# A mixture-of-experts stage: groups of 256 tokens with the up product turned, against blocks of 128 tokens with a transpose of h

## The chip, the cores and the metric

The kernel runs on one core of one Trainium2 chip. The metric is the device time of one execution in microseconds (us). The kernel before took 906.23 us, the median of 3 runs (905.14 to 906.29). The profile is of one more execution.

## The reference

Three stages follow each other: an attention with a state (4 x 8 heads, 768 positions, head size 48), a dense two-layer product (384 to 2048 to 384, leaky ReLU), and the stage that is changed, a choice of one expert for each of N = 3072 tokens (D = 384, E = 8 experts, F = 1024):

```python
logits = x @ w_gate + modality_bias[modality_id]
e_idx = np.argmax(logits, axis=1)
probs = softmax(logits); gate_w = probs[np.arange(N), e_idx]
for e in range(E):
    mask = e_idx == e
    if not mask.any():
        continue
    h = np.maximum(x[mask] @ w1[e], 0.0)          # 384 -> 1024
    out[mask] = gate_w[mask, None] * (h @ w2[e])  # 1024 -> 384
```

The modality bias is large beside the product with x, so only a few experts get tokens: as many as a modality prefers, and a few stray ones.

## The kernel before

All products are made from float32 numbers split in two: `a_hi` is `a` rounded to float32r, `a_lo` the rest, and a product is three matmuls (hi by hi, hi by lo, lo by hi) that add into the same PSUM bank. ScalarE (ACT) makes the hi part, VectorE (DVE) the lo part.

While the second stage finishes a tile of 512 tokens, the kernel picks each token's expert, counts a rank within the expert and writes the token's number into a list of that expert in memory (`id_list`, 24 indirect DMAs of POOL, line 1038). Each row of x, with its gate weight, goes to `x2_rows`. The expert with the most tokens of the first five tiles goes first; its weights are loaded and split ahead of time. The other experts follow, found from a table that DVE works out when all tokens are ranked (`blocks_begin` to `block_table`, lines 1696 to 1748); each engine reads the table into registers and branches on it.

The expert stage then goes through blocks of 128 tokens, each of one expert; a block that its expert doesn't fill works on empty rows too. For a block, SP loads 128 token numbers (`load_ids`, line 879), POOL gathers their rows (`gather`, line 1046), and TensorE (PE) does four things, written in this order by `pe_block`:

- `block_up` (line 643): h = x w1, with the transposed x as the stationary operand and w1 as the moving one, 512 columns at a time: 2 halves x 3 parts of D x 3 matmuls = 18.
- `block_t` of the next block (line 630): 3 transposes of x into PSUM. ACT and DVE split the result (`split_xt`).
- `block_down` of the block before (line 672): 8 parts of F x 3 = 24 matmuls of 384 columns, transposed h stationary, w2 moving.
- `block_ht` (line 653): 8 transposes of h, which ACT (line 1360) and DVE (line 1911) have meanwhile brought to SBUF with the ReLU. Then `split_ht` (lines 1378 and 1924) makes hi and lo of the transposed h.

DVE multiplies the result by the gate weight (`gated`, line 1906), and POOL scatters the rows into the output (`scatter`, line 1082). So the down product runs one block behind the up product. x, its transposes and the output tiles have two buffers, picked by the block's parity; transposed h has one.

Weights of one expert lie in SBUF as hi and lo, and a raw copy of the next expert's beside them (`w1_raw`, `w2_raw`, 1.5 MB each). When a block begins another expert, ACT and DVE split the raw copy over the old weights (`change_w1`, `change_w2`), and SP then loads the raw weights of the expert after it (lines 873 and 876). Where there is none, `after` gives the number of some expert, and its weights are loaded all the same; SP waits for them at the end (line 1011).

The first blocks are written out one by one: blocks 0 and 1 consist of tokens that are listed before the last tile's are. Blocks 2 and 3 need the whole list, and SP loads their numbers after the offsets table (`at_rdy`); those of block 4 come behind the first two raw weight loads in SP's queue.

Of the kernel before, what the change touches and what calls it, by code (L numbers as in the profile page):

```python
# [14 lines left out]
P = 128  # L15
# [17 lines left out]
TW = 512  # L33
# [6 lines left out]
BLOCKS = TOKT + EXPERTS - 1  # L40
# [71 lines left out]
class Blk:  # L112
# [5 lines left out]
    def next(self, k=1):  # L118
        return Blk(self.i, self.d + k)


def build(nc, q, k, v, beta, moe_w_in, moe_w_out, modality_id, w_gate, modality_bias, w1, w2, out):
    with ExitStack() as ctx:
# [6 lines left out]
        xt_bank, h_bank, ht_bank, o_bank = (bank[5], bank[6]), (bank[7], bank[0]), (bank[1], bank[2]), (bank[3], bank[4])  # L130
# [51 lines left out]
        for i in range(2):  # L182
# [37 lines left out]
        xt_hi = [sb(f"xt_hi{i}", [P, KT, P], F32R) for i in range(2)]  # L220
        xt_lo = [sb(f"xt_lo{i}", [P, KT, P], F32R) for i in range(2)]
        xb = [sb(f"xb{i}", [P, ROW]) for i in range(2)]
        ids = [sb(f"ids{i}", [P, 2], I32) for i in range(2)]
        meta_id = [sb(f"meta_id{i}", [P, 1], I32) for i in range(2)]
        meta = [sb(f"meta{i}", [P, 1]) for i in range(2)]

        PAD_E = 4
        NBK = BLOCKS + 2
# [13 lines left out]
        stored = sb("stored", [1, 2])  # L242

        table = sb("table", [1, 7, NBK], I32)

        sb = Region(nc, after_constants)
        h_sb = sb("h_sb", [P, FE])
        ht_hi = sb("ht_hi", [P, KE, P], F32R)
        ht_lo = sb("ht_lo", [P, KE, P], F32R)
        o_sb = [sb(f"o_sb{i}", [P, DM]) for i in range(2)]  # L250
# [7 lines left out]
            "first1_in first2_in raw1_in raw2_in w1h0 w1h1 w1l0 w1l1 w2h0 w2h1 w2l0 w2l1 ids_in0 ids_in1 xb_in0 xb_in1 xt_mm xth xt_rdy m1_mm relu_a relu_d gather_go scatter_go loads_done ht_mm hth ht_rdy m2_half m2_mm o_rdy out_s0 out_s1 meta_rdy").split()}  # L258
# [65 lines left out]
        def first_without(engine, x):  # L324
            return engine.value_load(table[0:1, 5, bass.ds(x.n, 1)], min_val=0, max_val=1)
# [32 lines left out]

        def by_8(ap):
            return ap.rearrange("p (g t) -> p g t", g=8)  # L360
# [14 lines left out]
        def list_at(engine, x):  # L375
            return engine.value_load(table[0:1, 0, bass.ds(x.n, 1)], min_val=0, max_val=LIST - P)
# [20 lines left out]
        def _(pe):  # L397
# [226 lines left out]
            def block_t(x):  # L624
                b, par = x.n, x.par
                pe.wait_ge(xb_in[par], x.half * 16 + 16)
                if not early(b):
                    pe.wait_ge(s.xt_rdy, b - 1)
                for m in range(KT):
                    mm = pe.transpose(xt_bank[par][:, P * m:P * m + P], xb[par][:, P * m:P * m + P], ident[:])  # L630
                mm.then_inc(s.xt_mm, 1)

            def block_up(x, count=None):
                b, par = x.n, x.par
                count = expert_count(pe, x) if count is None else count
                pe.wait_ge(s.xt_rdy, b + 1)
                pe.wait_ge(s.relu_a, b)
                pe.wait_ge(s.relu_d, b)
                for h in range(2):
                    pe.wait_ge(w1l[h], count)  # L640
                    for m in range(KT):
                        for a, w in ((xt_hi, w1_hi), (xt_hi, w1_lo), (xt_lo, w1_hi)):
                            mm = pe.matmul(h_bank[h][:], a[par][:, m, :], w[:, m, 512 * h:512 * h + 512],  # L643
                                           start=(m == 0 and a is xt_hi and w is w1_hi), stop=(m == KT - 1 and a is xt_lo))
                    mm.then_inc(s.m1_mm, 1)

            def block_ht(b):
                pe.wait_ge(s.relu_a, b + 1)
                pe.wait_ge(s.relu_d, b + 1)
                pe.wait_ge(s.ht_rdy, b * 2)  # L650
                for h in range(2):
                    for m in range(4):
                        mm = pe.transpose(ht_bank[h][:, P * m:P * m + P], h_sb[:, 512 * h + P * m:512 * h + P * m + P],  # L653
                                          ident[:])
                    mm.then_inc(s.ht_mm, 1)

            def block_down(x, count=None, by_halves=False):
                b, par = x.n, x.par
                count = expert_count(pe, x) if count is None else count
                if not early(b, 1):  # L660
                    pe.wait_ge(s.o_rdy, b - 1)
                if not by_halves:
                    pe.wait_ge(w2l[0], count)
                    pe.wait_ge(w2l[1], count)
                    pe.wait_ge(s.ht_rdy, b * 2 + 2)
                for h in range(2):
                    if by_halves:
                        pe.wait_ge(w2l[h], count)
                        pe.wait_ge(s.ht_rdy, b * 2 + h + 1)
                    for m in range(KE // 2 * h, KE // 2 * (h + 1)):  # L670
                        for a, w in ((ht_hi, w2_hi), (ht_hi, w2_lo), (ht_lo, w2_hi)):
                            mm = pe.matmul(o_bank[par][:, 0:DM], a[:, m, :], w[:, m, :],  # L672
                                           start=(m == 0 and a is ht_hi and w is w2_hi), stop=(m == KE - 1 and a is ht_lo))
                    mm.then_inc((s.m2_half, s.m2_mm)[h], 1)

            def pe_block(x):
                block_up(x)
                block_t(x.next())
                block_down(x.next(-1))
                block_ht(x.n)  # L680

            def slot(n, f):
# [26 lines left out]
                if n == TT - 1 and f >= FT - 2:  # L709
                    if f == FT - 2:  # L710
                        for b in range(3):
                            pe.wait_ge(drained[b], turns.uses[b])
                    block_t(Blk(0, f - FT + 2))
# [71 lines left out]
            block_down(Blk(0, 0), 1)  # L785
            block_ht(1)
            block_down(Blk(0, 1), 1)
            block_t(Blk(0, 2))

            pe.wait_ge(s.tab_rdy, 1)  # L790
            block_up(Blk(0, 2))
            block_t(Blk(0, 3))
            block_ht(2)

            with pe.Fori(1, (TOKT - 1) // 2) as i:
                for d in (1, 2):
                    pe_block(Blk(i, d))

            def last_blocks(x):
                pe_block(x)  # L800
                with pe.If(first_without(pe, x.next()) > 0):
                    block_down(x, by_halves=True)
                if x.n < BLOCKS - 1:
                    with pe.If(has_tokens(pe, x.next()) > 0):
                        last_blocks(x.next())

            last_blocks(Blk(0, TOKT - 1))
# [3 lines left out]
        def _(sp):  # L811
# [66 lines left out]
            def load_ids(x, at):  # L878
                sp.dma_start(ids[x.par][:], id_list[bass.ds(at, P), :]).then_inc(ids_in[x.par], 16)
# [16 lines left out]
            def slot(n, f):  # L896
# [41 lines left out]
                if n == TT - 1 and f == 9:  # L938
                    sp.wait_ge(s.scat, 16 * SUB * (TT - 1))
                    for x in (Blk(0, 0), Blk(0, 1)):  # L940
                        load_ids(x, sp.value_load(first_i[0:1, 1 + x.n:2 + x.n], min_val=0, max_val=LIST - P))
# [38 lines left out]
            def sp_block(x):  # L980
# [3 lines left out]
                with sp.If(changes(sp, x) > 0):  # L984
# [4 lines left out]
            sp.wait_ge(s.scat, 16 * TOKT)  # L989
            sp.wait_ge(s.meta_rdy, 2)  # L990
            for x in (Blk(0, 2), Blk(0, 3)):
                load_ids(x, list_at(sp, x))
# [3 lines left out]
            sp_block(Blk(0, 2))  # L996
            with sp.Fori(1, (TOKT - 1) // 2) as i:
                for d in (1, 2):
                    sp_block(Blk(i, d))

            def last_blocks(x):
                sp_block(x)
                if x.n < BLOCKS - 1:
                    with sp.If(has_tokens(sp, x.next()) > 0):
                        last_blocks(x.next())

            last_blocks(Blk(0, TOKT - 1))
            loads = sp.value_load(table[0:1, 1, BLOCKS - 1:BLOCKS], min_val=1, max_val=EXPERTS)
            sp.wait_ge(s.raw1_in, loads * 16 + 16)
            sp.wait_ge(s.raw2_in, loads * 16 + 16)  # L1010
            sp.sem_inc(s.loads_done, 1)
            for par in range(2):
                count = sp.value_load(table[0:1, 6, par:par + 1], min_val=16 * (TOKT // 2), max_val=16 * (BLOCKS + 1) // 2)
                sp.wait_ge(out_s[par], count)
                sp.sem_inc(s.loads_done, 1)
                sp.wait_ge(xb_in[par], count + 16)
# [986 lines left out]
```

## Time and profile before

| what | value |
|---|---|
| median of 3 runs | 906.23 us (905.14 to 906.29) |
| the profiled execution, first to last instruction | 907.1 us |
| PE busy | 838.0 us (92%) |
| DVE, ACT, POOL busy | 566.8, 350.5, 95.0 us |
| PE's first matmul of block 0 | 646.75 us |
| start of PE's last matmul | 896.36 us |

The expert stage is the part from 646.75 us on, some 260 us. No time of the profiled execution is known other than its span. The page's share of busy time is an average over all three stages; what counts here is read from the chain of waits and the timelines of the expert stage.

### The profile page before, as it was taken

What the parts mean: (1) busy time and instruction counts of PE and PEld (TensorE: products, weight loads), DVE (VectorE), ACT (ScalarE), POOL (GpSimd) and SP (SyncE); (2) the same over time, 40 slices, a digit from 0 to 9 for tenths busy, and PEclk for the clock granted to TensorE, in tenths of its full rate; (3) what the DMA queues carried; (4) which work ended last, traced back from release to release, by engine and by line L of the source; (5) the groups of instructions that cost most, each with busy time, mean ns of one, the idle gap of its engine ahead of it and who ended that gap; (6) DMA issues with size and microseconds to landing.
All of it is one profiled execution on the core that took longest, in us unless ns stands there. A gap on an engine that the chain in (4) does not pass through costs nothing.

```text
span 907.1 us, 26035 instructions
## 1 busy us (share of the span) xinstructions
PE 838.0 (92%) x10528; PEld 741.2 (82%) x10529; DVE 566.8 (62%) x1600; ACT 350.5 (39%) x615; POOL 95.0 (10%) x99
## 2 busy tenths in 40 slices
PE   3676789999999999999999999999988999999994
PEld 3566668889888888888888888789877999999984
DVE  5969895888777877887688843354652333333343
ACT  4456136443644454345534443323411222222231
POOL 1000000000000200020001100210112222122222
PEclk9977799999999999999999999999999999999998
DMA  7944262256325551375134413436151111111104
GB/s 115 299 124 81 61 143 63 65 110 136 49 55 108 106 89 29 94 126 101 29 86 94 81 30 89 60 84 201 41 170 45 44 38 45 39 44 44 35 27 161
DMA packets 148686, 78.01 MB, mean 86 GB/s; under 512 B 112864, under 2 KB 144608, under 8 KB 148192
## 3 DMA queue, kind: packets, MB, share of 16 engines
q1 hardware_dynamic: 143632, 66.59, 33.4%
q0 software_dynamic: 4096, 9.48, 3.4%
q8 instruction: 78, 1.28, 0.6%
q10 hardware_dynamic: 848, 0.39, 0.2%
q14 instruction: 32, 0.26, 0.1%
HBM read 59.30 MB, written 13.21 MB: 80 GB/s over the span
## 4 chain that ended last, share of the span: by engine, by line
PE 75%; DVE 8%; DMA 5%; ACT 4%; issue 3%; SPq 3%; POOL 1%; DVEq 0%; ACTq 0%; POOLq 0%
PE bank L574 20%; PE bank L556 18%; PE bank L672 10%; PE bank L643 10%; PE bank L653 2%; PE bank L453 2%; PE bank L473 2%; PE bank L502 1%; PE bank L484 1%; PE bank L534 1%; ACT gram_d L1122 1%; PE bank L463 1%; PE bank L422 1%; PE bank L433 1%; DMA ids<-id_list 1%
## 5 line engine op out<-in xcount | busy, mean ns | idle before, releaser
L574 PE MATMUL bank<-wo_hi,g_hi 128*128 128x392 f32 x384 | 136.6, 356 | 5.9 <-DVE g_lo L1603 5.6
L574 PE MATMUL bank<-wo_lo,g_hi 128*128 128x392 f32 x384 | 131.7, 343 | 0.0
L574 PE MATMUL bank<-wo_hi,g_lo 128*128 128x392 f32 x384 | 131.5, 342 | 0.0
L556 PE MATMUL bank<-x_hi,wi_hi 128*128 128x512 f32 x288 | 120.0, 417 | 1.9 <-ACT g_raw L1199 1.4
L1199 ACT ACTIVATE g_raw<-bank 128x512 f32<-128x512 f32 x96 | 57.3, 597 | 162.0 <-PE bank L556 161.8
L1598 DVE SCALAR_TENSOR_TENSOR g_raw<-g_raw 128x512 f32<-128x512 f32 x96 | 66.0, 688 | 83.9 <-ACT g_raw L1199 83.1
L556 PE MATMUL bank<-x_lo,wi_hi 128*128 128x512 f32 x288 | 114.4, 397 | 0.0
L556 PE MATMUL bank<-x_hi,wi_lo 128*128 128x512 f32 x288 | 114.3, 397 | 0.0
L1206 ACT ACTIVATE g_hi<-g_raw 128x512 fp32r<-128x512 f32 x96 | 60.8, 633 | 112.5 <-DVE g_raw L1598 112.5
L1603 DVE TENSOR_TENSOR g_lo<-g_raw,g_hi 128x512 fp32r<-128x512 f32 x96 | 66.1, 688 | 30.1 <-ACT g_hi L1206 28.8
L574 PEld LDWEIGHTS bank<-wo_hi,g_hi 128*128 128x128 f32 x384 | 72.6, 189 | 13.0 <-issue 9.2
L1924 DVE TENSOR_TENSOR ht_lo<-bank,ht_hi 128x512 fp32r<-128x512 f32 x50 | 32.2, 685 | 68.8 <-ACT ht_hi L1378 68.7
L1512 DVE TENSOR_TENSOR inv_t<-inv_t,inv_tmp 128x110 f32<-128x110 f32 (+35 forms) x366 | 74.8, 245 | 0.2
L1506 DVE TENSOR_TENSOR inv_tmp<-inv_a,inv_t 128x110 f32<-128x110 f32 (+35 forms) x366 | 74.5, 244 | 0.2
L574 PEld LDWEIGHTS bank<-wo_lo,g_hi 128*128 128x128 f32 x384 | 72.7, 189 | 1.9
L672 PE MATMUL bank<-w_hi,ht_hi 128*128 128x384 f32 x200 | 70.0, 350 | 3.9 <-DVE ht_lo L1924 3.4
L574 PEld LDWEIGHTS bank<-wo_hi,g_lo 128*128 128x128 f32 x384 | 72.7, 189 | 0.0
L672 PE MATMUL bank<-w_lo,ht_hi 128*128 128x384 f32 x200 | 67.7, 338 | 0.0
L672 PE MATMUL bank<-w_hi,ht_lo 128*128 128x384 f32 x200 | 67.6, 338 | 0.0
L1038 POOL DMA_INDIRECT id_list<-row_token,pos x24 | 30.6, 1276 | 346.8 <-PE bank L556 300.0
L556 PEld LDWEIGHTS bank<-x_hi,wi_hi 128*128 128x128 f32 x288 | 54.8, 190 | 14.5 <-ACT g_raw L1199 2.5
L556 PEld LDWEIGHTS bank<-x_hi,wi_lo 128*128 128x128 f32 x288 | 54.9, 191 | 12.7
(216 smaller groups left out, 1485.5 us busy)
## 6 DMA issues: line engine op xcount, KB each, us to landing
wo_lo<-wo_lo_d SPq DMA_DIRECT2D x80, 196.0 KB, 2.6
w_raw<-in_moe_w SPq DMA_DIRECT2D x4, 1536.0 KB, 8.2
x_rows<-stage SPq DMA_DIRECT2D x24, 192.5 KB, 3.5
kq_in_rows<-in_k SPq DMA_DIRECT2D x6, 768.0 KB, 7.2
k_raw<-in_k SPq DMA_DIRECT2D x24, 192.0 KB, 5.4
vals<-in_v SPq DMA_DIRECT2D x48, 96.0 KB, 2.7
kq_in_rows<-in_q SPq DMA_DIRECT2D x6, 768.0 KB, 7.6
x_raw<-y_t SPq DMA_DIRECT2D x33, 96.0 KB, 2.4
```

What stands on the lines that cost most here:

```text
L556: mm = pe.matmul(bank[0][:], a[:, m, P * f:P * f + P], x[:, m, :], start=(m == 0 and x is x_hi and a is wi_hi), stop=(m == KT - 1 and a is ...
L574: mm = pe.matmul(acc[i][:, 0:DX], g[f % 2][:, P * i:P * i + P], w, start=(f == 0 and k == 0), stop=(f == FT - 1 and k == 2))
L643: mm = pe.matmul(h_bank[h][:], a[par][:, m, :], w[:, m, 512 * h:512 * h + 512], start=(m == 0 and a is xt_hi and w is w1_hi), stop=(m == K ...
L672: mm = pe.matmul(o_bank[par][:, 0:DM], a[:, m, :], w[:, m, :], start=(m == 0 and a is ht_hi and w is w2_hi), stop=(m == KE - 1 and a is ht ...
L1038: pool.indirect_dma_start(out=id_list, out_offset=bass.IndirectOffsetOnAxis(ap=pos[:, j:j + 1], axis=0), in_=row_token[:, j, :], in_offset ...
L1199: act.activation(g_raw[f % 2][:], bank[0][:], ACT.Copy).then_inc(s.hs_ev, 1)
L1206: act.activation(g_hi[f % 2][:], g_raw[f % 2][:], ACT.Copy).then_inc(s.gh_ev, 1)
L1506: made.append(counted(dve.tensor_tensor(tmp[:, a:b, :], inv_a[:, j, j + 1 + a:j + 1 + b].unsqueeze(2).broadcast_to([P, b - a, cols]), inv_ ...
L1512: c = counted(dve.tensor_tensor(rows_t, rows_t, tmp[:, a:b, :], ALU.add))
L1598: dve.scalar_tensor_tensor(out=g_raw[f % 2][:], in0=g_raw[f % 2][:], scalar=0.01, in1=g_raw[f % 2][:], op0=ALU.mult, op1=ALU.max).then_inc ...
L1603: dve.tensor_tensor(g_lo[f % 2][:], g_raw[f % 2][:], g_hi[f % 2][:].bitcast(F32), ALU.subtract).then_inc(s.g_rdy, 1)
L1924: dve.tensor_tensor(ht_lo[:, 4 * h:4 * h + 4, :].rearrange("p a b -> p (a b)"), ht_bank[h][:], ht_hi[:, 4 * h:4 * h + 4, :].rearrange("p a ...
```

## The change

A group of 256 tokens (two halves of 128) takes the place of a block. In the up product w1 is now the stationary operand (128 columns of F at a time) and the transposed x of 256 tokens the moving one, so h comes out transposed. It lies in four PSUM banks, each with two parts of F. ACT writes the ReLU of a bank as `ht_hi` and DVE the rest as `ht_lo`, straight from that bank; `h_sb`, the transposes of h and the split of their result are gone. The down product of the two halves follows in the same group, behind the transposes of the next group's x. One DMA loads 256 token numbers; two indirect DMAs gather and two scatter. The table says for which group a next expert is to be loaded, and SP loads raw weights only then. The numbers of group 1 are loaded once the list is complete, those of group 2 once the offsets are known, ahead of the raw weights. Group 0 alone works ahead of the list's end.

```diff
-            def block_up(x, count=None):
-                pe.wait_ge(s.xt_rdy, b + 1)
-                pe.wait_ge(s.relu_a, b)
-                pe.wait_ge(s.relu_d, b)
-                for h in range(2):
-                    pe.wait_ge(w1l[h], count)
...
-                            mm = pe.matmul(h_bank[h][:], a[par][:, m, :], w[:, m, 512 * h:512 * h + 512],
...
+            def group_up(x, parts, count):
+                par = x.par
+                for f in parts:
+                    if f == 0:
+                        pe.wait_ge(s.xt_rdy, x.n * 2 + 2)
+                    if f % 4 == 0:
+                        pe.wait_ge(w1l[f // 4], count)
+                    if f % 2 == 0 and not early(x.n, 1):
+                        pe.wait_ge(s.ht_rdy, x.n * 4 - 3 + f // 2)
+                    to = h_bank[f // 2][:, GW * (f % 2):GW * (f % 2) + GW]
                     for m in range(KT):
...
+                        for w, a in ((w1_hi, xt_hi), (w1_hi, xt_lo), (w1_lo, xt_hi)):
+                            mm = pe.matmul(to, w[:, m, P * f:P * f + P], a[par][:, m, :],
...
+            def group_down(x, count):
+                for t in range(HALVES):
+                    if not early(x.n, 1):
+                        pe.wait_ge(s.o_rdy, x.n * 2 - 1 + t)
+                    for m in range(KE):
+                        if t == 0 and m % 2 == 0:
+                            if m % 4 == 0:
+                                pe.wait_ge(w2l[m // 4], count)
+                            pe.wait_ge(s.ht_rdy, x.n * 4 + m // 2 + 1)
...
-            def pe_block(x):
-                block_up(x)
-                block_t(x.next())
-                block_down(x.next(-1))
-                block_ht(x.n)
+            def pe_group(x):
+                count = expert_count(pe, x)
+                group_up(x, range(KE), count)
+                for part in range(HALVES):
+                    group_t(x.next(), part)
+                group_down(x, count)
...
-            block_up(Blk(0, 0), 1)
+            group_up(Group(0, 0), range(3), 1)
             ranks(TT - 1)
-            block_ht(0)
-            block_up(Blk(0, 1), 1)
+            group_up(Group(0, 0), range(3, KE), 1)
             pe.wait_ge(s.last_taken, 1)
...
+            group_down(Group(0, 0), 1)
+            for part in range(HALVES):
+                group_t(Group(0, 1), part)
             pe.wait_ge(s.tab_rdy, 1)
...
+            def sp_group(x):
+                next_ids(x)
+                with sp.If(asks_for_next(sp, x) > 0):
                     load_next_w1(expert_count(sp, x), after(x))
                     load_next_w2(expert_count(sp, x), after(x))
+            sp.wait_ge(s.scat, 16 * TOKT)
+            load_ids(Group(0, 1), sp.value_load(first_i[0:1, 2:3], min_val=0, max_val=LIST - GW))
             sp.wait_ge(s.at_rdy, 1)
...
+            next_ids(Group(0, 0))
             sp.wait_ge(s.tab_rdy, 1)
-            load_next_w1(1, after(Blk(0, 0)))
-            load_next_w2(1, after(Blk(0, 0)))
...
+            load_next_w1(1, after(Group(0, 0)))
+            load_next_w2(1, after(Group(0, 0)))
+            next_ids(Group(0, 1))
...
+            def relu_hi(x, part):
+                act.wait_ge(s.m1_mm, x.n * 4 + part + 1)
+                act.activation(ht_hi[:, 2 * part:2 * part + 2, :].rearrange("p a b -> p (a b)"), h_bank[part][:], ACT.Relu
+                               ).then_inc(s.hth, 1)
...
+            def relu_lo(x, part):
+                dve.wait_ge(s.hth, x.n * 4 + part + 1)
+                at = slice(2 * part, 2 * part + 2)
+                dve.scalar_tensor_tensor(out=ht_lo[:, at, :].rearrange("p a b -> p (a b)"), in0=h_bank[part][:], scalar=0.0,
+                                         in1=ht_hi[:, at, :].rearrange("p a b -> p (a b)").bitcast(F32),
+                                         op0=ALU.max, op1=ALU.subtract).then_inc(s.ht_rdy, 1)
```

ACT's order in a group is: the split of w2 where the expert changes, four `relu_hi`, two `split_xt` of the next group, the split of w1 where the next group changes it. DVE's is: the lo part of that w2 split, `relu_lo` 0, `keep_meta`, `relu_lo` 1 to 3, two `split_xt`, the lo part of a w1 split, two `gated`.

## Rows read from the trace of the kernel before

**Rows 1.** The page's part 1: busy time, share and instructions of each engine.
```profile
PE 838.0 (92%) x10528; PEld 741.2 (82%) x10529; DVE 566.8 (62%) x1600; ACT 350.5 (39%) x615; POOL 95.0 (10%) x99
```

**Rows 2.** The chain of waits, one block in mid-stage: start us, us, what.
```profile
785.29 4.11 PE bank L643 x18
789.40 0.33 PE bank L630 x3
789.73 4.18 PE bank L672 x24
793.91 0.87 PE bank L653 x8
```

**Rows 3.** Groups by line: count | busy us, mean ns of one | idle before, releaser.
```profile
L653 PE MATMUL bank<-ident,h_sb 128*128 128x128 f32 x200 | 25.9, 272 | 0.5 <-issue 0.5
L1378 ACT ACTIVATE ht_hi<-bank 128x512 fp32r<-128x512 f32 x50 | 27.2, 595 | 93.1 <-PE bank L653 93.1
L1924 DVE TENSOR_TENSOR ht_lo<-bank,ht_hi 128x512 fp32r<-128x512 f32 x50 | 32.2, 685 | 68.8 <-ACT ht_hi L1378 68.7
L1241 ACT ACTIVATE xt_hi<-bank 128x384 fp32r<-128x384 f32 x26 | 12.7, 491 | 51.2 <-PE bank L630 51.2
L1755 DVE TENSOR_TENSOR xt_lo<-bank,xt_hi 128x384 fp32r<-128x384 f32 x26 | 14.4, 556 | 3.8 <-ACT xt_hi L1241 3.2
L1760 DVE TENSOR_TENSOR w_lo<-w_raw,w_hi 128x1536 fp32r<-128x1536 f32 x4 | 6.9, 1756 | 2.7 <-ACT w_hi L1244 2.7
```

**Rows 4.** The chain of waits: the split of w1 for the second expert.
```profile
876.72 1.50 ACT w_hi L1244
```

**Rows 5.** The chain of waits: matmuls of 32 and of 8 columns, one behind the other.
```profile
651.13 0.34 PE bank L618 x3
651.47 0.45 PE bank L621 x4
```

**Rows 6.** Timeline of PE: start us, us, engine line, out<-in, [idle before <-releaser].
```profile
646.75 0.47 PE L643 MATMUL bank<-w_hi,xt_hi 128*128 128x512 f32 x1 [0.47 <-issue]
669.93 0.50 PE L643 MATMUL bank<-w_hi,xt_hi 128*128 128x512 f32 x1 [1.23 <-DVE xt_lo L1755]
682.98 0.90 PE L630 MATMUL bank<-ident,xb 128*128 128x128 f32 x3 [2.18 <-DMA xb<-x_rows,ids]
891.64 0.41 PE L672 MATMUL bank<-w_hi,ht_hi 128*128 128x384 f32 x1 [1.74 <-DVE ht_lo L1924]
896.36 0.34 PE L672 MATMUL bank<-w_hi,ht_lo 128*128 128x384 f32 x1
```

**Rows 7.** The chain of waits from the last list entries to block 4's rows.
```profile
653.13 1.03 POOL id_list L1038
657.02 3.85 DMA id_list<-row_token,pos
661.64 1.69 DMA ids<-id_list
665.49 1.01 POOL xb L1046
670.22 8.71 DMA ids<-id_list
684.07 5.44 PE bank L672 x24
```

**Rows 8.** PE alone by windows: us, busy, granted clock, DMA share, GB/s.
```profile
683.00:684.00 1.00, 0.89 (x3) 0.50 0.15 54
```

**Rows 9.** Line 1011, SP's wait for raw weights: duration ns min/median/max, first and last start.
```profile
L1011 SPq EVENT_SEMAPHORE  x1: 1663/1663/1663, 902.2 to 902.2; - x1
```

**Rows 10.** Timeline of POOL: the last scatter.
```profile
898.20 0.99 POOL L1082 DMA_INDIRECT out<-o_sb,meta_id  x1 [3.01 <-DVE o_sb L1906]
```

**Rows 11.** DMA issues of POOL: count, median us from issue to landing.
```profile
xb<-x_rows,ids POOLq DMA_INDIRECT x27, 3.1
out<-o_sb,meta_id POOLq DMA_INDIRECT x25, 2.6
```

More of the change, by code:

```diff
@@ L647, in block_ht @@
[L647 to L670, printed above, removed]
+            def group_up(x, parts, count):
+                par = x.par
+                for f in parts:
[6 more added lines that the diff above has]
+                    to = h_bank[f // 2][:, GW * (f % 2):GW * (f % 2) + GW]
+                    for m in range(KT):
+                        for w, a in ((w1_hi, xt_hi), (w1_hi, xt_lo), (w1_lo, xt_hi)):
+                            mm = pe.matmul(to, w[:, m, P * f:P * f + P], a[par][:, m, :],
+                                           start=(m == 0 and w is w1_hi and a is xt_hi), stop=(m == KT - 1 and w is w1_lo))
+                    if f % 2:
+                        mm.then_inc(s.m1_mm, 1)
@@ L1007, in _ @@
[L1007 to L1010, printed above, removed]
+                        last_groups(x.next())
+            last_groups(Group(0, SURE - 1))
+            loads = sp.value_load(table[0:1, 6, 2:3], min_val=16, max_val=16 * (EXPERTS - 1))
+            sp.wait_ge(s.raw1_in, loads + 16)
+            sp.wait_ge(s.raw2_in, loads + 16)
@@ L1086, in _ @@
[L1086 to L1102 removed]
+                par = x.par
@@ new lines, in scatter, with pool_group @@
+                for part in range(HALVES):
+                    pool.wait_ge(s.o_rdy, x.n * 2 + part + 1)
+                    pool.sem_inc(s.scatter_go, 1)
+                    pool.indirect_dma_start(out=out, out_offset=bass.IndirectOffsetOnAxis(
+                        ap=meta_id[par][:, part:part + 1], axis=0), in_=o_sb[par][:, part, :], in_offset=None,
+                        bounds_check=last_token, oob_is_err=False).then_inc(out_s[par], 16)
+            def pool_group(x):
+                gather(x.next(2))
+                scatter(x)
@@ L1384, in act_block, with act_group @@
+            def act_group(x):
+                with act.If(changes(act, x) > 0):
+                    change_w2(x)
+                for part in range(4):
+                    relu_hi(x, part)
+                for part in range(HALVES):
+                    split_xt(x.next(), part)
                 with act.If(changes(act, x.next()) > 0):
                     change_w1(x)
-                change = changes(act, x)
-                with act.If(change > 0):
-                    change_w2(x, 0)
-                split_ht(x.n)
@@ L1390, in act_block @@
-                with act.If(change > 0):
-                    change_w2(x, 1)
-            relu(0)
+            relu_hi(Group(0, 0), 0)
             exps(TT - 1)
-            split_ht(0)
-            relu(1)
-            split_ht(1)
-            split_xt(Blk(0, 2))
+            for part in range(1, 4):
+                relu_hi(Group(0, 0), part)
+            for part in range(HALVES):
+                split_xt(Group(0, 1), part)
             act.wait_ge(s.tab_rdy, 1)
-            with act.If(changes(act, Blk(0, 2)) > 0):
-                change_w1(Blk(0, 1))
@@ L1940, in dve_block, with dve_group @@
+            def dve_group(x):
                 change = changes(dve, x)
                 with dve.If(change > 0):
-                    split_w2(0, expert_count(dve, x))
-                split_ht(x.n)
-                gated(x.next(-1))
-                with dve.If(change > 0):
-                    split_w2(1, expert_count(dve, x))
+                    for h in range(2):
+                        split_w2(h, expert_count(dve, x))
+                relu_lo(x, 0)
+                keep_meta(x)
+                for part in range(1, 4):
+                    relu_lo(x, part)
+                for part in range(HALVES):
+                    split_xt(x.next(), part)
+                with dve.If(changes(dve, x.next()) > 0):
+                    for h in range(2):
+                        split_w1(h, expert_count(dve, x.next()))
+                for part in range(HALVES):
+                    gated(x, part)
@@ L1977, in last_blocks, with last_groups @@
+            gated(first, 1)
+            for part in range(HALVES):
+                split_xt(Group(0, 1), part)
+            dve_group(Group(0, 1))
+            dve_group(Group(0, 2))
+            with dve.Fori(1, (SURE - 1) // 2) as i:
+                for d in (1, 2):
+                    dve_group(Group(i, d))
+            def last_groups(x):
+                dve_group(x)
+                if x.n < GROUPS_MAX - 1:
                     with dve.If(has_tokens(dve, x.next()) > 0):
-                        last_blocks(x.next())
```

322 lines of the change are left out of this document (124 added, 198 removed).

## The prediction, made before the changed kernel was run

> **What bounds the kernel now.** I read the page's busy time first, then the chain of waits over the expert stage, then the timelines of single engines where the chain leaves PE. PE is busy for 92% of the span [rows 1]. In mid-stage the chain is PE without a break: up 4.11, transposes of the next x 0.33, down 4.18, transposes of h 0.87, in all 9.49 us a block [rows 2]. The 200 transposes of h, 8 a block, say that there are 25 blocks [rows 3], and they cost 25 x 9.49 = 237.3. So PE's own instructions set the end here, and an edit pays by what it does to them, or where PE waits.
>
> PE waits or slows at four places. From 646.75 to the end of its last matmul (started at 896.36, end about 896.71) are 249.96 us [rows 6]. Of these 237.3 are the blocks, less 0.33 for an x transpose that lies ahead, and 0.87 are the ranks (two rows of 0.34 and 0.45 and a first matmul of 0.08) [rows 2, 5]. So 12.2 are waits and slow matmuls: block 2 waits for its xt_lo (PE begins it at 669.93), block 4 for its rows (2.18, its token numbers took 8.71), the matmuls behind that wait are slow, and the last block waits for its transposed h (1.74) [rows 6, 7]. Behind the last matmul are another 10.4 us to the end of the span, since SP waits until 903.9 (902.2 and 1.66) for raw weights that no group uses [rows 9].
>
> **Part 1: how many groups.** The second expert's weights are split at 876.7, just ahead of the last block's up product [rows 4]. So the first expert fills 24 blocks and the second one. 24 blocks of 128 are 12 groups of 256, and the second expert makes one more: 13 groups, the work of 26 blocks. The half group of empty rows is paid in what follows.
>
> **Part 2: PE's work in a group.** The down product of two halves is 48 matmuls of 384 columns as now, at 4.18/24 = 0.1742: 8.36 us. The transposes of x are 6 at 0.11: 0.66. The 16 transposes of h that two blocks make fall away: 1.74 [rows 2]. The up product is 72 matmuls of 256 columns for 36 of 512: as many columns, twice the weight loads. No matmul of 256 columns stands in the trace, so it is bounded. The up matmuls come every 4.11/18 = 0.2283 and the down ones every 0.1742, so 128 columns cost 0.0541, and the line through both gives 0.1201 at 256 columns. From below: matmuls of 32 and 8 columns, which stream almost nothing, come every 0.34/3 = 0.113 and 0.45/4 = 0.1125 [rows 5], so a full weight load takes 0.1125 by itself, and less than that a matmul can't cost. From above: load and stream one behind the other, 0.1125 + 256 x 0.0541/128 = 0.221. At 384 columns the same sum would be 0.275, and the row has 0.174, so there the load is hidden. I take 0.1201, nearest the two long rows, and keep in mind that it is only 0.008 above a bare load. The up product is then 72 x 0.1201 = 8.65, against 8.22 for two blocks.
>
> The Trainium skill (TensorE: Matmul & The Clock Gate, "Back-to-back issue gap") gives an isolated gap of N/2.4 + 2.5 ns, 109 ns for 256 columns as an estimate; with it the 936 up matmuls would take 10 us less than I count. The rows speak against it: at 384 columns it gives 162.5 ns where the trace has 174, and 109 lies below the 112.5 of a bare load.
>
> A group is 8.65 + 0.66 + 8.36 = 17.67 us, and 13 are 229.7. Against 237.3 that is **7.5 us less**.
>
> **Part 3: what has to keep up.** The four ReLU steps, each some 0.6 on ACT and 0.69 on DVE like the splits of h they replace, and the splits of x, 0.49 and 0.56 twice [rows 3], fill some 3.4 us of ACT and 5.4 of DVE (with two gated and two copies) in 17.67. The last bank's parts are ready about 1.5 us after the up product, and PE needs them 0.66 + 18 x 0.174 = 3.8 us after it: slack 2.3. The next group's xt_lo is ready about 2.8 us after the up product, 6 before it is needed. The four banks of h are free when the next up product begins, since the down product between them needed all of them. So no wait is added between groups. If this cover is gone, each microsecond of wait costs 13.
>
> At the change of expert, the split of w1 is 3 us on ACT and 3.5 on DVE [rows 3, 4] beside 8.36 us of down product; w2's lies beside 8.65 of up product, and DVE's first ReLU step waits behind it until some 6 us into that product, when its other steps still follow one bank at a time. The last block's wait (about 2.8 us with the slow matmuls after it) goes.
>
> **Part 4: the start.** The first up product needs both halves of x split: half a microsecond later, 647.2 [rows 3, 6]. With the ranks inside it, it ends at 647.2 + 8.65 + 0.87 = 656.7, and the down product of group 0 at 665.1. Group 1's transposes then need its rows. The chain to them is the one that ran until 665.49 [rows 7]: POOL's four list entries, their landing, SP's load of numbers, two gathers. It begins about half a microsecond earlier, as the ranks stand after 27 matmuls of 0.12 (and 0.45 later start) where they stood after 18 of 0.228. So the second gather goes out at about 665.0, and it lands 3.1 later [rows 11], at 668.1. PE idles for 3.0 us. Then 0.66 of transposes and the split of the second half, 1.4 (what it took before: 668.5 to 669.93): group 1's up begins at 670.2, where block 2's began before. Behind the waiting transposes in PE's queue stands only this group; DVE's table is ready by then (it takes three small steps more, half a microsecond).
>
> After the 2.18 us wait before, the granted clock was 0.50, which is 1.2 GHz; the three transposes took 0.90 for 0.33 and the down product 5.44 for 4.18 [rows 2, 6 to 8], 1.8 us lost. The new idle time is longer, so I count the same 1.8. Block 4's wait and its price go: group 2's numbers are loaded ahead of the raw weights now, and group 3's, behind them, have a whole group's time. In all the start still loses 0.45 + 3.0 + 1.4 + 1.8, and 0.3 for first instructions: 6.95 where the whole stage lost 12.2, **5.2 us less**. PE ends at 647.2 + 229.7 + 0.9 + 3.0 + 1.4 + 1.8 + 0.3 = 884.3.
>
> **Part 5: the end.** Without raw weights to wait for, the last scatter sets the end. It went out 1.5 us after the last matmul [rows 6, 10] and lands 2.6 later [rows 11]; the closing steps took 907.1 - 903.9 = 3.2 from SP's last long wait [rows 9], of which some are done already: 2.8. So 6.9 us where 10.4 stood: **3.5 less**. If the closing waits on something else, nothing: 0.
>
> **The sum.** 884.3 + 6.9 = 891.2 for a span of 907.1, 15.9 us less (7.5, 5.2 and 3.5, less 0.3 of rounding and of one transpose). The span stands 0.9 above the median of the runs shown, and I take the difference off that median: 906.2 - 15.9 = 890.3.
>
> **Rivals.**
> The weight loads show. 936 up matmuls of 256 columns have only 0.008 us between the line and the bare load. From 0.1201 + 15.9/936 = 0.137 on, the kernel is not faster at all, and with load and stream in turn (0.221) it would be 94 us slower, 984. For it: twice the loads, and each has half the stream to hide behind. Against: at 384 columns 0.174 of a possible 0.275, and nothing but the load to see at 8 columns. A rule of the Trainium skill speaks for it: a weight load overlaps a running matmul only where their row groups differ (TensorE: Matmul & The Clock Gate, "The mechanism" of part 3), and here all use all rows. By that rule 0.174 would not stand in the trace either. 6%.
>
> The loads show a little, 0.125 to 0.135: 895 to 904. 13%.
>
> Group 1's rows come late. The raw weight load starts at about 667, while the second gather is landing, and DVE's table no longer holds it back; block 4's numbers took 8.71 beside such loads [rows 7]. Four microseconds more of idle time and as much again of slow clock as I count give 896. Against: the numbers are loaded before the weights. 14%.
>
> The load hides fully, 0.1125: 7.1 us less, 883. 9%.
>
> The end doesn't move, as the last scatter or POOL's own closing sets it: 893.8. 14%.
>
> **How the numbers follow.** The forecast as worked out has 44%. Its own range is 887 to 893. With the smaller rivals the range is 883 to 899; beyond it lie the upper half of the loads that show a little, loads that show, and little below. About 0.2%, 1.8 us, is what a measurement can tell from no change. Faster by more needs less than 904.4: all cases but the first rival and something unseen, 0.90. The rest is 0.03 for no change and 0.07 for slower.
>
> **What would show it.** Right: up matmuls at starts 0.120 apart; a group every 17.7 us with no idle time before the down product; 13 groups; one pair of 1.5 MB loads; a wait of about 3 us before group 1's transposes and a granted clock of 0.50 after it; the last scatter about 1.5 us after the last matmul and the end 5 to 6 us later. Wrong: starts 0.13 or more apart, idle time before the down product, PE that waits for numbers or rows again in groups 2 and 3.

## The result, and the profile after

The changed kernel took 900.64 us, the median of 4 runs (899.8 to 902.57), beside 906.26 for the kernel before; the ratio is 0.9936 (0.9917 to 0.9954). That is faster, but by 5.6 us where 15.9 were forecast, and outside the range of 883 to 899. The profiled execution has a span of 898.2 us.

The groups themselves came out as forecast. These rows of the chain of waits are one group in mid-stage (start us, us, what), and the row of line 650 from the page's groups gives the count, 312 for each of three kinds, 936 in all:

```profile
703.15 0.65 PE bank L635 x6
703.81 8.35 PE bank L665 x48
712.15 8.65 PE bank L650 x72
```

```profile
L650 PE MATMUL bank<-xt_hi,w_hi 128*128 128x256 f32 x312 | 89.4, 287 | 2.1 <-DVE xt_lo L1731 1.2
```

The up product is 8.65 us, 0.1201 a matmul, the value on the line through [rows 2]. A group is 17.65 us, there are 13, and from group 1's up product on PE doesn't wait up to its last matmul.

The start did not. These rows of the same chain answer to [rows 7]; the two lines behind them are from PE's timeline and answer to [rows 6].

```profile
654.84 6.61 DMA id_list<-row_token,pos
662.17 1.83 DMA ids<-id_list
666.16 6.38 DMA xb<-x_rows,ids
672.58 1.55 PE bank L635 x6
675.30 10.21 PE bank L650 x72
```

```profile
645.46 0.36 PE L650 MATMUL bank<-xt_hi,w_hi 128*128 128x256 f32 x1 [0.94 <-issue]
672.58 1.54 PE L635 MATMUL bank<-ident,xb 128*128 128x128 f32 x6 [9.04 <-DMA xb<-x_rows,ids]
```

PE waits 9.04 us for group 1's rows, where 3.0 were forecast. The last list entry landed 6.61 us after its issue, not 3.85 [rows 7], and the second gather 6.38 after, not 3.1 [rows 11]. Then the six transposes took 1.55 instead of 0.66 and the up product 10.21 instead of 8.65, since the granted clock was at the lower of its two levels for part of that time. In the windows of all engines (us; busy of PE, PEld, DVE, ACT, POOL; PEclk; DMA share; GB/s) it is 0.50 over the transposes, and 0.85 in the mean over the up product (the second and third line).

```profile
664.00:673.00 9.00, 0.42 (x2) 0.42 (x3) 0.83 (x2) 0.00 (x0) 6.12 (x6) 0.73 0.81 296
672.58:675.30 2.72, 1.54 (x7) 1.15 (x7) 1.12 (x2) 0.98 (x2) 0.00 (x0) 0.50 1.05 378
675.30:685.50 10.20, 10.20 (x74) 10.20 (x75) 2.22 (x5) 1.79 (x3) 1.92 (x2) 0.85 0.27 92
```

The first of these windows is the one in which the second gather is landing: the DMA engines are busy for 0.81 of it and move 296 GB/s, and 378 just behind it. The largest transfers issued then are the raw weights, 1.5 MB each. SP's timeline has their two issues. In the changed kernel both stand ahead of the second gather (issued at 666.16, the first fence). In the kernel before the first of them is 2.2 us behind its second gather (665.49, [rows 7]; the second fence).

```profile
664.55 0.37 SPq L860 DMA_DIRECT2D w_raw<-in_moe_w  x1
665.71 0.37 SPq L863 DMA_DIRECT2D w_raw<-in_moe_w  x1
```

```profile
667.68 0.38 SPq L873 DMA_DIRECT2D w_raw<-in_moe_w  x1
```

And the end moved little. PE's last matmul ends at 888.57 and the span 9.6 us later, where 10.4 stood before and 6.9 were forecast. The last scatter is out and SP through at 894.0. What ends last is POOL's closing, an instruction that the trace calls DRAIN and that follows the last instruction of POOL's program (duration ns, start): it ends at 897.7. In the kernel before, in the second fence, it was there too and ended at 906.9, 1.4 us after SP was through.

```profile
L126 POOLq DRAIN  x1: 7112/7112/7112, 890.6 to 890.6; - x1
L126 SPq DRAIN  x1: 13/13/13, 894.0 to 894.0; - x1
```

```profile
L123 POOLq DRAIN  x1: 7861/7861/7861, 899.0 to 899.0; - x1
L123 SPq DRAIN  x1: 13/13/13, 905.5 to 905.5; - x1
```

### The profile page after: what moved, and what is told of

Its sections match the earlier page's. It is cut to its first block, busy times and chain, and to the rows that moved or that the text cites. A ratio compares the mean times of both kernels' runs of the same rounds, so it can differ in the third digit from the quotient of the medians.

```text
span 898.2 us, 25627 instructions
## 1 busy us (share of the span) xinstructions
PE 828.0 (92%) x10844; PEld 753.6 (84%) x10845; DVE 551.2 (61%) x1559; ACT 337.7 (38%) x594; POOL 97.4 (11%) x103
## 4 chain that ended last, share of the span: by engine, by line
PE 78%; DVE 10%; ACT 4%; DMA 3%; issue 2%; SPq 1%; POOL 0%; POOLq 0%; DVEq 0%; ACTq 0%
PE bank L580 21%; PE bank L562 18%; PE bank L650 12%; PE bank L665 11%; DVE inv_t L1487 2%; DVE inv_tmp L1481 2%; PE bank L459 2%; PE bank L428 2%; PE bank L479 2%; ACT gram_d L1110 2%; PE bank L508 1%; PE bank L490 1%; PE bank L540 1%; PE bank L469 1%; PE bank L635 1%
## 5 line engine op out<-in xcount | busy, mean ns | idle before, releaser
L1344 ACT ACTIVATE ht_hi<-bank 128x512 fp32r<-128x512 f32 x52 | 31.0, 597 | 165.1 <-PE bank L650 165.1
L650 PE MATMUL bank<-xt_hi,w_hi 128*128 128x256 f32 x312 | 89.4, 287 | 2.1 <-DVE xt_lo L1731 1.2
L650 PE MATMUL bank<-xt_hi,w_lo 128*128 128x256 f32 x312 | 89.0, 285 | 0.0
L650 PE MATMUL bank<-xt_lo,w_hi 128*128 128x256 f32 x312 | 89.0, 285 | 0.0
L1885 DVE SCALAR_TENSOR_TENSOR ht_lo<-bank,ht_hi 128x512 fp32r<-128x512 f32 x52 | 36.0, 692 | 77.2 <-ACT ht_hi L1344 77.1
L665 PE MATMUL bank<-w_hi,ht_lo 128*128 128x384 f32 x208 | 70.0, 337 | 0.0
## 6 DMA issues: line engine op xcount, KB each, us to landing
x_rows<-stage SPq DMA_DIRECT2D x24, 192.5 KB, 3.5
```

The source lines that it names most:

```text
L650: mm = pe.matmul(to, w[:, m, P * f:P * f + P], a[par][:, m, :], start=(m == 0 and w is w1_hi and a is xt_hi), stop=(m == KT - 1 and w is w ...
L665: mm = pe.matmul(o_bank[t][:, 0:DM], a[:, m, P * t:P * t + P], w[:, m, :], start=(m == 0 and a is ht_hi and w is w2_hi), stop=(m == KE - 1 ...
L1344: act.activation(ht_hi[:, 2 * part:2 * part + 2, :].rearrange("p a b -> p (a b)"), h_bank[part][:], ACT.Relu).then_inc(s.hth, 1)
L1885: dve.scalar_tensor_tensor(out=ht_lo[:, at, :].rearrange("p a b -> p (a b)"), in0=h_bank[part][:], scalar=0.0, in1=ht_hi[:, at, :].rearran ...
```

## The experiments

The two unchanged stages ahead end at a different time in each execution: the expert stage's first up matmul starts between 643.27 and 646.32 us in the ten traces of kernels with groups. So beside the ratio to the kernel before, with its interval, I give "stage": from that matmul to the end of the span. It is 907.1 - 646.75 = 260.4 us before and 898.2 - 645.46 = 252.7 after. A stage is read from one trace. Medians are fit for a comparison where they come from the same job: e1 to e4 ran beside a kernel before of 907.46 us, e5 to e8 beside 905.74, e9 and e10 beside 908.73.

**e1, weights behind the rows.** One line in SP's program.

```diff
             sp.wait_ge(s.tab_rdy, 1)
+            sp.wait_ge(xb_in[1], 32)
             load_next_w1(1, after(Group(0, 0)))
```

> The changed kernel, with SP's first two raw weight loads held back until the rows of group 1 have landed. Theory A (the weight loads, which the earlier table lets out while the gather is being set up, delay the gather's landing from 3.1 to 6.4 us): the second gather lands about 3.1 us after its issue, PE waits 5.7 instead of 9.0 us for group 1's rows, and the time falls by 3.3 us to about 897.3. Theory B (the gather is slow by its own company: the list's late landing and two further gathers behind it on POOL): the landing stays at 6.4, the wait at 9.0 us, and the time at 900.6. If the weights, now later, are missed anywhere, a wait would appear at the last group, whose w1 they are; I expect none.

896.69 us, 0.9882 (0.986 to 0.9903); stage 251.2. From its chain and PE's timeline:

```profile
653.81 7.22 DMA id_list<-row_token,pos
665.86 3.07 DMA xb<-x_rows,ids
671.68 11.23 PE bank L650 x72
```

```profile
668.97 1.54 PE L635 MATMUL bank<-ident,xb 128*128 128x128 f32 x6 [6.47 <-DMA xb<-x_rows,ids]
```

The gather lands in 3.07 us: theory A. The other traces agree: it lands after 3.1 to 3.3 us in all five that hold the weights back (this one, e5, e6, e7, e10), and after 5.9 to 6.5 in all five that don't (the changed kernel, e2, e3, e4, e8). The wait falls by 2.6 and not 3.3, as the list took 0.6 longer in this execution, and the slow clock cost 1.0 more (11.23 for 10.21), so the stage gains only 1.5 in the trace. The medians, of two jobs, say 4.0; 1.0 of it is the earlier start of the stage in this execution, and the rest of the difference stays open.

**e2, the absent expert's loads back.**

```diff
-                with sp.If(asks_for_next(sp, x) > 0):
+                with sp.If(changes(sp, x) > 0):
```

with the two counts that SP waits for at the end raised by 16.

> The changed kernel, but at the change of expert SP loads the raw weights that come after it again, although no group uses them, and waits for them at the end. By the prediction's fifth part the loads set the end and cost 3.5 us: 904.1. By the rival (the end is set by POOL's closing after its last indirect DMA, 7.1 us here and 7.9 before) they cost 0 to 0.8 us: 900.6 to 901.4, with POOL's closing still the last to end.

900.51 us, 0.9932 (0.9905 to 0.9959); stage 254.2, 1.5 more, all of it at the start (a wait of 9.78 for 9.04 and an up product of 10.91 for 10.21 behind it). The span ends 9.7 us after PE's last matmul (887.81), as without the loads (9.6), and POOL closes last again, 4 us after SP:

```profile
L126 POOLq DRAIN  x1: 7116/7116/7116, 889.8 to 889.8; - x1
L126 SPq DRAIN  x1: 13/13/13, 892.9 to 892.9; - x1
```

So in the changed kernel these loads cost nothing, and the rival holds there. They go out earlier here than they did before: 8.6 and 6.9 us ahead of the end of PE's last matmul (879.17 and 880.88), for 7.1 and 2.2 in the kernel before (889.61 and 894.49). That they did not set the end of the kernel before either is read from its rows, where POOL's closing ends 1.4 us after SP; no run takes the loads out of that kernel. Whether they made its closing longer (7.86 for 7.11) stays open.

**e3, no last scatter.** In `scatter`, the second half is passed over for groups behind group 11; SP's counts follow.

> The changed kernel without the scatter of the second half in the groups behind group 11; here that is the last group's empty half, of which no row is written anyway. PE and DVE do all their work as before. If the end hangs on POOL's closing, about 7 us after its last indirect DMA has been issued, that DMA now stands 4.2 us earlier and the end comes 4 us earlier: about 896.5, 5.5 us after PE's last matmul. If the end hangs on PE, DVE or on the landing of rows, it stays within 1 us: 900.

896.69 us, 0.9887 (0.9858 to 0.9917); stage 248.7, 4.0 less. POOL's closing begins 3.9 us earlier, while PE and DVE still work, and the span ends 5.2 us after PE's last matmul, as expected:

```profile
888.85 0.62 DVE o_sb L1881
```

```profile
L126 POOLq DRAIN  x1: 7061/7061/7061, 886.7 to 886.7; - x1
```

**e8, POOL's program ends late.** Two waits behind POOL's last instruction, for the scatters' landing and SP's last count.

> The changed kernel, with two waits at the very end of POOL's program, for the last scatter's landing and for SP's last count, so that POOL's program ends about 3 us later than at 890.6. If its closing of 7.1 us is a fixed length behind its program's end, the span grows by 3 us, 898.2 to about 901. If the closing waits for something that runs from the last indirect DMA, it shortens by those 3 us to about 4, and the span stays at 898.

904.69 us in one run, span 902.8, stage 257.0. PE's last matmul ended at 890.43, so the tail is 12.4 us for 9.6, 2.8 more; the other 1.5 us of the longer stage lie at its start (a wait of 9.43 and an up product of 11.35 behind it). POOL's closing begins 5.5 us after PE's last matmul, where it was 2.0: the waits held POOL 3.4 us longer, about the 3 that I expected, and the closing was 0.4 shorter:

```profile
L126 POOLq DRAIN  x1: 6702/6702/6702, 895.9 to 895.9; - x1
```

So it doesn't run from the last indirect DMA, in which case it would have been 3.4 shorter: here and in e3 the end comes 6.7 to 7.1 us behind the end of POOL's program. What it does in that time no trace here shows.

**e4, stores behind the list.** SP waits for the list and loads group 1's numbers before it stores the last tile's rows.

```diff
+            sp.wait_ge(s.scat, 16 * TOKT)
+            load_ids(Group(0, 1), sp.value_load(first_i[0:1, 2:3], min_val=0, max_val=LIST - GW))
             for part in range(SUB):
                 store_rows(TT - 1, part)
...
-            sp.wait_ge(s.scat, 16 * TOKT)
-            load_ids(Group(0, 1), sp.value_load(first_i[0:1, 2:3], min_val=0, max_val=LIST - GW))
```

> The changed kernel, with the four stores of the last tile's rows put behind the list's landing and the load of group 1's numbers in SP's queue. Theory A2 (the stores share the DMA engines with the list's entries and stretch the landing of the last from 3.9 to 6.6 us): the list lands at about 657.5 instead of 661.5, the numbers at 660, the rows' stores at about 662 to 663, and the gathers are issued about 2 us earlier than at 664.8: 898.6. Rival (the list's landing is slow by itself, its entries being 8 bytes each): the list lands at 661.5 all the same, the stores follow, and the gathers come some 3 to 4 us later: 904.

901.25 us, 0.9943 (0.9926 to 0.9961); stage 253.9, 1.2 more. The list lands 3.79 us after its last issue, as theory A2 has it. But the rows, stored later, now hold back the gather, so nothing is gained, and the 898.6 of the expectation is missed:

```profile
653.94 3.79 DMA id_list<-row_token,pos
660.37 3.99 DMA x_rows<-stage
666.56 5.85 DMA xb<-x_rows,ids
```

**e5, PE busy in the gap**, on e1.

```diff
             group_down(Group(0, 0), 1)
+            for i in range(30):
+                pe.matmul(h_bank[3][:, 0:DM], ht_hi[:, i % KE, 0:P], w2_hi[:, i % KE, :], start=True, stop=True)
```

> e1_weights_behind_rows with 30 matmuls of 384 columns, whose result nobody reads, put on PE between group 0's down product and group 1's transposes, into a bank of h that is free by then. They take 30 x 0.174 = 5.2 of the 6.5 us in which PE waited for rows. Theory C (the granted clock of 0.50 after that wait is what makes the six transposes take 1.55 instead of 0.66 us and the up product 11.23 instead of 8.65): with PE busy, both are back at 0.66 and 8.65, and the time falls by 3.5 us, 896.7 to 893.2. Rival (these matmuls are slow for another reason, such as the weight loads that land at the same time): both stay as slow, 896.7 or above.

893.34 us, 0.9858 (0.9831 to 0.9885); stage 247.8, 3.4 less than e1's. The granted clock is 1.00 throughout, where it was 0.50 and 0.76 over e1's transposes and up product:

```profile
662.85 5.37 PE L780 MATMUL bank<-w_hi,ht_hi 128*128 128x384 f32 x30
668.94 0.88 PE L635 MATMUL bank<-ident,xb 128*128 128x128 f32 x6 [0.72 <-DMA xb<-x_rows,ids]
```

```profile
671.12 8.89 PE bank L650 x72
```

The transposes take 0.88 for 1.54 and the up product 8.89 for 11.23, 3.0 us less, while the weight loads go on landing beside them. So the clock's fall after a wait is a price of its own, and theory C holds. The other half microsecond isn't the clock's: the rows landed 24.0 us after the stage's start here and 24.55 in e1, as the list took 6.68 for 7.22.

**e6, half of the last group**, on e1: a table row says whether a group's second half has tokens. Without them, PE, DVE and POOL leave that half out in the groups behind group 11.

> e1_weights_behind_rows with one row more in the table, which says whether a group's second half has tokens. Groups behind group 11 do the down product, the gating and the last scatter of that half only then; where it has none, POOL issues that scatter (of no row) ahead of the first half's. The last group's half is empty here. If the end follows PE's last matmul and POOL's last indirect DMA together, both come 4.2 us earlier: 896.7 to 892.5. If POOL's closing counted from something else (the transfers of the whole kernel, PE's end), it would be 896.7 or between. The table's five steps more, some 1.2 us, are covered by the wait for rows.

892.74 us, 0.9868 (0.9838 to 0.9899); stage 246.6, 4.6 less than e1's, of which the half's 24 matmuls are 4.2. The last down product is 24 matmuls, and POOL's closing starts 2.3 us after it:

```profile
877.15 4.20 PE bank L672 x24
```

```profile
L126 POOLq DRAIN  x1: 6824/6824/6824, 883.7 to 883.7; - x1
```

**e7, all three** (e1, e5, e6).

> e1, e5 and e6 in one: weights behind the rows, matmuls in the gap, and no work on the last group's empty half. The parts stand at three places of PE's order and should add: 896.7 - 3.5 - 4.2 = 889.0, by chance near the time that the prediction gave for the change as it stands.

888.85 us, 0.9812 (0.9786 to 0.9838); stage 243.0, 8.2 less than e1's. The parts, 3.4 and 4.6, add. The medians say less: against the kernel before of the same job e1 gains 10.8 us, e5 12.4, e6 13.0 and e7 16.9. The ratios of e5 and e6 overlap with e1's, so there the single traces, in which the shorter steps can be seen, carry the point.

**e9, the kernel before with its weights behind block 4's rows.**

```diff
             sp.wait_ge(s.tab_rdy, 1)
+            at = list_at(sp, Blk(0, 4))
+            sp.wait_ge(s.meta_rdy, 3)
+            load_ids(Blk(0, 4), at)
+            sp.wait_ge(xb_in[0], 48)
             load_next_w1(1, after(Blk(0, 0)))
             load_next_w2(1, after(Blk(0, 0)))
-            sp_block(Blk(0, 2))
...
```

> The kernel before, blocks of 128 and all, with one edit at its start: the numbers of block 4 are loaded ahead of the two raw weight loads, and these wait until block 4's rows have landed. It takes away the collision that the kernel before had (block 4's numbers took 8.71 us, PE waited 2.3, and the slow clock after that cost 1.8). I expect 4.1 us less: 906.2 to 902.1. With it both kernels stand without the collision, and the distance to e1 (896.7), which still has a slow clock of 3.5 us at its start, or to e5 (893.3), which has none, should be what the groups and the end are worth: 7.5 and 0.8 by PE's instructions and POOL's closing, less the half microsecond of the later start and what group 1's rows still make PE wait. If it gains nothing, the wait for rows was covered in the kernel before.

Of `sp_block(Blk(0, 2))` only its weight loads at a change of expert are left.

908.88 us beside 908.73 for the kernel before in the same job: 1.0 (0.9986 to 1.0013); stage 262.9, 2.5 more than before in the one trace of each. My expectation was wrong. The collision moved one block on: the weights now meet the scatter of an early block, which lands after 6.93 us, the next numbers wait for its buffer, and PE waits for block 5's rows instead of block 4's, with the slow down product behind it:

```profile
677.99 6.93 DMA out<-o_sb,meta_id
685.42 3.81 DMA ids<-id_list
694.13 5.80 PE bank L672 x24
```

```profile
693.27 0.55 PE L630 MATMUL bank<-ident,xb 128*128 128x128 f32 x3 [2.96 <-DMA xb<-x_rows,ids]
```

In e1 the loads are held back in the same way, and PE doesn't wait behind group 1. A block is 9.5 us and a group 17.7, so the loads may fit beside one group and not beside one block; that this is the reason is argued, not tested. The last list entry lands 5.11 us after its issue in this trace, for 3.85 in the trace before, although the kernel is the same up to there.

**e10, early gate weights**, on e7.

```diff
             choose(TT - 1)
+            gates(TT - 1)
             relu_lo(first, 0)
...
-            gates(TT - 1)
```

with `exps` ahead of the first `relu_hi` on ACT, and 8 matmuls in the gap.

> e7_all_three with the gate weights of the last tile worked out right after the choice of experts, ahead of the first ReLU step, on ACT and on DVE, and 8 instead of 30 matmuls in the gap. The four stores of the last rows then start at about 648.6 instead of 652.7 and are nearly done when the list's entries go out. If the list landed late (6.4 us) because it shares the DMA engines with the stores, it lands after 3.8 now, the numbers are there at about 659.5 and the second gather lands at 664 instead of 667.5: 3.5 us less, 888.9 to 885.4. If the list's landing was late for another reason, the time stays at 888.9, or rises by the slow clock, since fewer matmuls fill the gap (892).

889.54 us, 0.9793 (0.9774 to 0.9812); stage 240.5, 2.5 less than e7's. The median doesn't fall, but the job's median of the kernel before was 3 us higher than in e7's: against it e10 gains 19.2 us and e7 16.9. The stores go out 3.2 us after the first matmul, ahead of the list's entries, which land after at most 3.8 us, and PE gets its rows 21.1 us after that matmul, against 23.6 in e7 (the second line stops at the window's end, one transpose short):

```profile
646.32 0.36 PE L657 MATMUL bank<-xt_hi,w_hi 128*128 128x256 f32 x1 [0.93 <-issue]
667.41 0.77 PE L642 MATMUL bank<-ident,xb 128*128 128x128 f32 x5 [1.61 <-DMA xb<-x_rows,ids]
```

```profile
649.47 1.80 SPq L862 DMA_DIRECT2D x_rows<-stage  x4
```

Whether e10 beats e7 in time is not settled, as their intervals overlap. Both are faster than the changed kernel and the one before.

## Why the prediction was wrong

The direction was right, the size was not: 5.6 us came where 15.9 were forecast. Two steps failed, the two landings in part 4 and what sets the end in part 5, and the base from which the forecast was taken was off. On spans the forecast was 891.2 and the profiled execution has 898.2. Step by step:

- Part 1, 13 groups, and part 2, 17.67 us each: right (17.65). The first rival, weight loads that show, is out: in mid-stage the up matmuls stand 0.1201 apart, where load and stream in turn would be 0.221. So is the rule of the Trainium skill that was weighed with it (TensorE: Matmul & The Clock Gate, "The mechanism"), that a load overlaps a running matmul only where their row groups differ; here both use all rows, and they overlap. The same section names a second case, a load into the background weight buffer, which no run here can tell apart from this. The floor of 0.1125 was set a little too high: the transposes of h in [rows 2], 8 in 0.87 us, come every 0.109.
- Part 3, nothing waits between groups, the change of expert is covered: right. The last block's wait is gone.
- **Part 4 failed**, at the sentence "the second gather goes out at about 665.0, and it lands 3.1 later". The two landings on that path were taken from a median row and from a chain in which each had the DMA engines more to itself. The list took 6.61 for 3.85 (2.8 us) and the gather 6.38 for 3.1 (3.3 us): 6.0 together, the whole excess of the wait, 9.04 for 3.0.

  Both landings are stretched by other transfers, and the change moved those closer. For the gather: the table was ready at 663.6 instead of 666.9, 1.3 of it because the stage began earlier and the rest because DVE has fewer other steps between, where the forecast took the table to need half a microsecond more. So the raw weights went out ahead of the second gather (e1: 3.07 without them).

  For the list: its last entry went out 2.1 us after the first of the four stores of rows, and 3.6 after it before (652.79 and 654.84, 653.38 and 657.02). Without the stores beside it, it lands after 3.8 (e4, e10), with them after 6.4 to 7.4 in the eight other traces with groups. But the 3.85 of before was one execution; in e9 the same start took 5.11, so only part of the 2.8 is surely the change's.

  The rival "group 1's rows come late" named the raw weights, which are 3.3 of the 6.0, and no rival named the list; that its four microseconds were two thirds of the whole is luck. The slow clock behind the wait cost 0.89 + 1.56 = 2.45 for 1.8 (that it is the clock, e5 shows).
- **Part 5 failed**: "without raw weights to wait for, the last scatter sets the end". I read SP's wait [rows 9] as what ends last, since it was the last wait with a name, and did not look at what the other engines close with. POOL's closing, about 7 us behind its program, sets the end. For the changed kernel e3 and e8 show it, and e2 shows that the loads cost nothing there; for the kernel before it is read from the rows, where the closing ends 1.4 us after SP. So 0.8 us came instead of 3.5, from its being 7.1 long and not 7.9, for which no run shows the reason. The rival "the end doesn't move", with POOL's own closing as its reason, was right.
- The base was off. I took the profiled execution of before, 907.1, to stand 0.9 above the median. In all runs of both kernels the time is 1.7 to 1.95 above the span (900.12 for 898.2). So that execution took about 909, 2.7 above the median. Its stage ahead was late as well: 646.28 at its last matmul, against 644.5 after. Of the 10.3 us between forecast and median, 7.0 are spans. The other 3.3 are this: the forecast takes a median 0.9 below the span, and the changed kernel's median is 2.4 above the span of its profiled execution.

What the stage gained, from the end of the stage ahead (646.28 and 644.52): 260.8 to 253.7, 7.1 us. The groups gave 7.5 and the end 0.8, so the start gave back about 1. Counted in rows, its waits and slow matmuls were 12.7 before (12.2, and 0.47 ahead of the first matmul), and in the changed kernel the first matmul's delay of 0.94, the waits of 9.04 and 1.17 and the clock's 2.45 make 13.6. So a forecast of the steady part alone would have been near what the stage gained, by luck, since the end and the start nearly cancel. With the collision, the clock and the empty half seen to, e7 reaches 888.85; that the forecast for the change as it stands was near it is chance too.

A gather's row in the timeline doesn't show how late it lands. The Trainium skill (Perfetto Trace Analysis, "DMA Instruction — SWDGE (GPSIMD)") says that the row of such a DMA ends when its descriptors are written, not when the data has moved. The rows agree: the second gather's row lasts 1.02 us in both landings, 3.07 and 6.38; only the chain and the landing column tell them apart.

## What to carry to other kernels

A change that makes one engine finish a table earlier also lets out whatever waited for that table; list the loads that go out with it, and order those that nobody needs soon behind the small transfers that PE is about to wait for. Take a landing time from rows with the same traffic beside them, and from more than one execution, not from the median. For the end of a kernel, look at every engine's closing instructions, not only at the last wait that has a name.

## What the runs showed of the hardware that was not expected

POOL's closing takes 6.7 to 7.9 us after its program's end in every trace looked at (7.86 and 7.47 with blocks, 6.70 to 7.12 with groups), also when its program waits for its last indirect DMA to land (e8), and ends the span in all of them. The second gather of group 1, of 128 rows, landed after 3.1 to 3.3 us without the 1.5 MB loads and after 5.9 to 6.5 with them issued just ahead of it. The last 128 list entries of 8 bytes landed after 3.8 with the four stores of 192.5 KB out of their way, after 3.85 and 5.11 where the first store was issued 3.6 us ahead, and after 6.4 to 7.4 where it was issued some 2 us ahead. After waits of 6.5 and 9.0 us the granted clock was 0.50, the level of 1.2 GHz, and the matmuls behind the wait took 3.5 and 2.45 us longer; matmuls that compute nothing of use, put into the wait of 6.5 us, won 3.0 of the 3.5 back.
